# Batch 0's attention: the third tile's queries and keys loaded ahead of w_in, zero products in two waits, and w_in's split inside tiles two and three

## The chip, the core and the metric

One core of a Trainium2 chip runs the whole program. The metric is the device time of one execution in microseconds. A core has TensorE (PE in the profile; its weight loads are shown apart as PEld), VectorE (DVE), ScalarE (ACT), GpSimd (POOL) and SyncE (SP), which here issues nearly all the DMAs. TensorE has two clock levels, 1.2 and 2.4 GHz; the profile shows the granted share, 0.50 or 1.00.

## The reference, cut to what matters

Three layers follow each other. The change touches the start of the first two, for batch 0.

```
# attention, 2 batches, 8 heads, 768 tokens, head 64: chunks of 32 queries see
# 8 memory keys, 16 tokens to the left, their own 32 and 8 to the right
scores = scale * q_c @ k_full.T;  a = exp(scores - max);  a = a / (sum(a) + 1e-9)
x = a @ v_full                                     # tokens x 512
# gated unit
h = gelu(x @ w_in)                                 # 512 x 1024, halves u and v
v_n = (v - mean) / sqrt(var + 1e-6) * g_ln
x1 = x + (u * (w_sg @ v_n + b_sg)) @ w_out
# eight experts, one for each token (with carry-over from the token before)
out = p[e] * (relu(x1 @ w1[e]) @ w2[e])
```

## The kernel before, in words

Tokens are cut into tiles of 128: J = 6 tiles for each of B = 2 batches. Where full precision is wanted, a matrix is split into a high part in a reduced format and the rest (`hi`, `lo`), and `product` (L968) issues three matmuls, hi times hi, hi times lo, lo times hi. ScalarE casts the high part, VectorE subtracts it to get the low one.

**Loads.** SyncE's queue (L293 to L346) issues the loads in the order of its code. `load_att` (L295) brings one tile's queries and keys (768 KB, semaphore `s_qk`) and then its values (512 KB, `s_att`) into one of three buffers; from the fourth tile on it waits until the values product of three tiles before is done (`s_av`). In batch 0 the order is: tiles one and two, the v half of w_in (`load_win`, 1 MB, L329), tile three; then tiles four to six as buffers come free; then the rest of the weights (`load_weights`, L319).

**Attention of batch 0 on TensorE** (L1064 to L1082). 36 products of a 128x128 bf16 tile of zeros (`warm`, NWARM) run while the first keys arrive. Then, for each tile j:

- `scores(j)` (L978): 32 fp32 products, each recorded as two small matmuls, 64 in all;
- `v_product(i, first)` and `v_product(i, second)` (L1040): x times the v half of w_in, two of its four row blocks each, six matmuls of 512 columns; `first` and `second` are halves of K = 4. The first of them waits for all four low parts of w_in (`s_wlo`, K);
- `values(j)` (L1010): 64 small matmuls, probabilities times values;
- `transpose_x(j)` (L1029) and `transpose_prob(j)` (L998): four 128x128 transposes each.

In the loop of L1071 the order is: scores of tile j+1, the second half of v for tile j-2, values of j, the first half of v for j-1, transposes of x of j, transposes of the probabilities of j+1. These orders are written out by hand; each engine runs its own stream in order.

**The other engines.** VectorE takes maximum and difference of the scores (`scores_to_shifted`, L634), the sums (L655), normalises (L666) and makes the low part of x transposed (L676). ScalarE takes exponentials (`probabilities`, L439), copies transposed probabilities (L446), casts x transposed (L454) and copies v out of its bank (`copy_v`, L459). The split of w_in's rows hangs on `attention_chunks` (L284): all four blocks of the v half in tile one (ScalarE `high_weight` L433, after `probabilities(1)`; VectorE `low_weight` L625, after `normalise(0)`), the four blocks of the u half in tile six.

GpSimd writes the constants; the first is `warm` (L351), 128x128 bf16.

```
attention_chunks = [range(K)] + [range(0)] * (J - 2) + [range(K, NWIN)]
...
if b == 0 and i == 0:
    pe.wait_ge(s_wlo, K)
...
mm(ps[:, 7, 0:P], warm[:, :], warm[:, :], start=True, stop=True)
```

Of the kernel before, what the change touches and what calls it, by code (L numbers as in the profile page):

```python
# [5 lines left out]
def build_program(nc, att_in, w_in, w_sg, w_out, w_out_t, g_ln, b_sg, w_gate, w1, w2, x1_dram, out):  # L6

    F32 = mybir.dt.float32
    BF16 = mybir.dt.bfloat16
# [7 lines left out]
    P = 128  # L17
# [5 lines left out]
    K = D // P  # L23
# [24 lines left out]
    with ExitStack() as ctx:  # L48
        def sb(name, shape, dt=F32):
            return ctx.enter_context(nc.sbuf_tensor(name, shape, dt))  # L50
# [19 lines left out]
        mhalf = sb("mhalf", [P, 1])  # L70
        warm = sb("warm", [P, P], BF16)

# [162 lines left out]
        NCONST = 18 + B  # L235
        NWARM = 36
        NFILL = 18
# [45 lines left out]

        attention_chunks = [range(K)] + [range(0)] * (J - 2) + [range(K, NWIN)]  # L284
        norm_chunks = range(NWIN, NWIN + NWSG)
# [8 lines left out]
        def _(sp):  # L294
            def load_att(g):  # L295
                if g >= NATT:
                    sp.wait_ge(s_av, g - NATT + 1)
                n, qk = g % NATT, QW + KW
                sp.dma_start(att[n][:, 0:qk], att_in[g // J, g % J, :, 0:qk]).then_inc(s_qk[n], 16)
                sp.dma_start(att[n][:, qk:ATTW], att_in[g // J, g % J, :, qk:ATTW]).then_inc(s_att[n], 16)  # L300

# [23 lines left out]
            for b in range(B):  # L325
                for g in range(NATT if b else 0, J + (NATT - 1 if b + 1 < B else 0)):
                    load_att(b * J + g)
                    if b == 0 and g == 1:
                        load_win(slice(FU, 2 * FU), s_winv)  # L329
                    if b == 0 and g == J - 1:  # L330
                        load_weights()
                if b == 0:
# [93 lines left out]
        def _(act):  # L426
# [11 lines left out]
            for b in range(B):  # L438
# [39 lines left out]
                for j in range(J):  # L478
                    if j + 1 < J:
                        probabilities(j + 1)  # L480
                    if j >= 2:
                        copy_v(j - 2)
                    if b == 0:
                        for n in attention_chunks[j]:
                            high_weight(n)
                    high_xT(j)
                    if j + 1 < J:
                        copy_probT(j + 1)
# [129 lines left out]
        def _(dve):  # L618
# [14 lines left out]
            for b in range(B):  # L633
# [51 lines left out]
                for j in range(J):  # L685
                    if j + 1 < J:
                        scores_to_shifted(b, j + 1)
                    normalise(j)
                    if b == 0:
                        for n in attention_chunks[j]:  # L690
                            low_weight(n)
                    if j + 1 < J:
                        sums(b, j + 1)
                    low_xT(j)
# [270 lines left out]
        def _(pe):  # L965
            mm = nc.tensor.matmul

            def product(bank, a_hi, a_lo, b_hi, b_lo, first, last, within=None):  # L968
# [6 lines left out]
                return mm(bank, a_lo, b_hi, start=False, stop=last)  # L975

            for b in range(B):
                def scores(b, j):  # L978
# [61 lines left out]
                def v_product(i, ks):  # L1040
                    if ks[0] == 0:
                        pe.wait_ge(s_xT, b * J + i + 1)
                        if i >= 2:
                            pe.wait_ge(s_v, b * NV + i - 1)
                        if b == 0 and i == 0:
                            pe.wait_ge(s_wlo, K)
                    cols = slice(i * P, (i + 1) * P)
# [17 lines left out]
                if b == 0:  # L1065
                    pe.wait_ge(s_warm, 1)
                    for _ in range(NWARM):
                        mm(ps[:, 7, 0:P], warm[:, :], warm[:, :], start=True, stop=True)
                    scores(b, 0)
                    transpose_prob(b, 0)  # L1070
                for j in range(J):  # L1071
                    if j + 1 < J:
# [238 lines left out]
```

## Time and profile before

| what | us |
|---|---|
| median of 3 runs | 435.7 (432.54 to 436.33) |
| the profiled execution, its own time | 435.51 |
| its span, first to last instruction | 433.8 |
| TensorE busy | 408.3 (94% of the span) |
| VectorE busy | 236.4 (55%) |
| ScalarE busy | 191.3 (44%) |

The profiled execution's time is 1.7 us longer than its span. Batch 0's attention lies in the first 52 us of the span. Times in the rows below are microseconds from the span's start. In a timeline, a row gives start, duration, engine, line, operation, what it writes and reads, how many were merged (x64), and in brackets how long the engine was idle before it and what released it; "issue" means that the profile shows nothing that it waited for.

### The profile page before, as it was taken

Reading aid. Unit: us, or ns where it says so; the run is one execution under the profiler, and the core shown is the slowest. Engines: PE = TensorE matmul, PEld = TensorE weight load, DVE = VectorE, ACT = ScalarE, POOL = GpSimd, SP = SyncE. Lnnn points to the kernel's source line nnn. Section 1 sums busy time; section 2 is a strip of 40 time slices with the busy share of each in tenths; the row PEclk is TensorE's granted clock in tenths of the full one; section 3 lists DMA queues with packets and bytes.
Section 4 is the critical chain, followed back from the end, with each engine's and each line's share of the span. In section 5 each row is a group of like instructions: output and inputs, shape, how many; then the busy total and the mean of one; then the engine's idle time right before and its main releaser. Section 6 shows DMA issues by size and latency. Waiting matters only on the chain.

```text
span 433.8 us, 9630 instructions
## 1 busy us (share of the span) xinstructions
PE 408.3 (94%) x3582; PEld 341.0 (79%) x3583; DVE 236.4 (55%) x412; ACT 191.3 (44%) x292; POOL 52.5 (12%) x71
## 2 busy tenths in 40 slices
PE   6479999999989999999998799999999999999992
PEld 5367889998778788999774688888888888888881
DVE  2646569275347625566588927951128283687110
ACT  2323667212214345343424528843258283785330
POOL 2100022000000002100002011210111312212110
PEclk9989999899999999999999999999999999999998
DMA  8739940000437250000764965991117648292110
GB/s 311 274 124 340 401 173 0 2 0 8 164 105 271 93 195 0 2 0 0 264 239 134 354 225 175 328 354 65 48 48 246 222 164 303 78 317 82 48 38 22
DMA packets 23677, 67.42 MB, mean 155 GB/s; under 512 B 1934, under 2 KB 1950, under 8 KB 23648
## 3 DMA queue, kind: packets, MB, share of 16 engines
q1 hardware_dynamic: 21024, 59.38, 38.4%
q0 software_dynamic: 2624, 7.63, 5.0%
q8 instruction: 22, 0.36, 0.3%
q14 instruction: 7, 0.06, 0.0%
HBM read 60.71 MB, written 7.08 MB: 156 GB/s over the span
## 4 chain that ended last, share of the span: by engine, by line
PE 90%; issue 3%; DVE 3%; DMA 1%; ACT 0%; DVEq 0%; POOL 0%; ACTq 0%; POOLq 0%
PE ps L971 25%; PE ps L974 24%; PE ps L975 24%; PE ps L1219 3%; PE ps L993 2%; PE ps L1024 2%; PE ps L1212 2%; PE ps L1006 2%; PE ps L1037 2%; PE ps L1090 1%; PE ps L1089 1%; DMA att<-att_in 1%; DVE experts L622 1%; PE ps L1116 1%; PE ps L1156 1%
## 5 line engine op out<-in xcount | busy, mean ns | idle before, releaser
L622 DVE TENSOR_TENSOR experts<-raw,experts 128x1024 f32 (+1 forms) x64 | 75.0, 1219 | 4.9 <-ACT experts L431 4.9
L431 ACT CAST experts<-raw 128x1024 f32 (+1 forms) x64 | 64.9, 1050 | 9.2 <-DMA raw<-w 6.5
L919 DVE TENSOR_TENSOR hT_lo<-ps,hT_hi 128x512 fp32r<-128x512 f32 x30 | 20.7, 691 | 80.7 <-ACT hT_hi L556 80.7
L971 PE MATMUL ps<-experts,hT_hi 128*128 x120 | 49.2, 410 | 1.2 <-DVE hT_lo L919 1.2
L974 PE MATMUL ps<-experts,xsT_hi 128*128 x120 | 48.1, 401 | 0.0
L971 PE MATMUL ps<-experts,xsT_hi 128*128 x120 | 46.9, 391 | 0.7 <-DVE xsT_lo L787 0.7
L975 PE MATMUL ps<-experts,hT_lo 128*128 x120 | 46.9, 391 | 0.0
L974 PE MATMUL ps<-experts,hT_hi 128*128 x120 | 46.9, 390 | 0.0
L975 PE MATMUL ps<-experts,xsT_lo 128*128 x120 | 46.7, 389 | 0.0
L397 POOL DMA_INDIRECT xs<-x,gidx x17 | 19.7, 1157 | 113.4 <-DMA x<-x_sb 54.6
L974 PE MATMUL ps<-wsg_lo,vn_hi 128*128 128x384 f32 x96 | 32.9, 342 | 0.0
L971 PE MATMUL ps<-wsg_hi,vn_hi 128*128 128x384 f32 x96 | 32.8, 342 | 0.0
L975 PE MATMUL ps<-wsg_hi,vn_lo 128*128 128x384 f32 x96 | 32.8, 341 | 0.0
L412 POOL DMA_INDIRECT out<-y,sidx x15 | 19.0, 1265 | 99.4 <-ACT y L562 99.4
L552 ACT ACTIVATE h_sb<-ps 128x512 f32<-128x512 f32 x30 | 18.0, 599 | 29.1 <-PE ps L975 28.9
L971 PEld LDWEIGHTS ps<-experts,hT_hi 128*128 128x128 f32 x120 | 22.5, 188 | 8.5 <-issue 4.9
L385 POOL TENSOR_TENSOR rstd<-veps,mhalf 128x1 f32<-128x1 f32 x12 | 9.6, 799 | 154.1 <-DVE veps L703 154.1
L518 ACT CAST gT_hi<-gated 128x384 fp32r<-128x384 f32 x16 | 8.2, 514 | 44.3 <-DVE gated L749 44.3
L971 PEld LDWEIGHTS ps<-experts,xsT_hi 128*128 128x128 f32 x120 | 22.5, 188 | 6.0 <-issue 1.2
L556 ACT CAST hT_hi<-ps 128x512 fp32r<-128x512 f32 x30 | 17.6, 588 | 21.6 <-PE ps L1219 21.6
L975 PEld LDWEIGHTS ps<-experts,hT_lo 128*128 128x128 f32 x120 | 22.5, 188 | 4.7
L975 PEld LDWEIGHTS ps<-experts,xsT_lo 128*128 128x128 f32 x120 | 22.6, 188 | 4.2
(197 smaller groups left out, 807.6 us busy)
## 6 DMA issues: line engine op xcount, KB each, us to landing
raw<-w SPq DMA_DIRECT2D x32, 1024.0 KB, 5.9
att<-att_in SPq DMA_DIRECT2D x12, 768.0 KB, 5.0
att<-att_in SPq DMA_DIRECT2D x12, 512.0 KB, 6.7
x<-x_sb SPq DMA_DIRECT2D x12, 256.0 KB, 2.4
wsg_f<-w_sg SPq DMA_DIRECT2D x1, 2304.0 KB, 13.1
win_f<-w_in SPq DMA_DIRECT2D x2, 1024.0 KB, 8.5
wout_f<-w_out SPq DMA_DIRECT2D x1, 1024.0 KB, 15.2
woutT<-w_out_t SPq DMA_DIRECT2D x1, 1024.0 KB, 11.2
```

What stands on the lines that cost most here:

```text
L385: nc.gpsimd.tensor_tensor(rstd[:, j:j + 1], veps[:, j:j + 1], mhalf[:, :], ALU.pow).then_inc(s_rstd, 1)
L397: pool.indirect_dma_start(out=xs[t % 2][:, :], out_offset=None, in_=x1_dram[:, :], in_offset=bass.IndirectOffsetOnAxis(ap=gidx[:, t:t + 1] ...
L412: pool.indirect_dma_start(out=out, out_offset=bass.IndirectOffsetOnAxis(ap=sidx[:, t:t + 1], axis=0), in_=y_sb[t % 2][:, :], in_offset=Non ...
L431: nc.scalar.copy(experts[:, ds(slot + place(c), CH)], raw[:, c * CH:(c + 1) * CH]).then_inc(s_hi, 1)
L552: nc.scalar.activation(h_sb[:, n * BANK:(n + 1) * BANK], ps[:, 1 + n, :], ACT.Relu).then_inc(s_relu, 1)
L556: nc.scalar.copy(hT_hi[:, n * (KF // 2):(n + 1) * (KF // 2), :], ps[:, 3 + n, :].rearrange("p (k t) -> p k t", k=KF // 2)).then_inc(s_hT_h ...
L622: nc.vector.tensor_tensor(experts[:, ds(slot + (place(c) + MAT // 2), CH)], raw[:, c * CH:(c + 1) * CH], experts[:, ds(slot + place(c), CH ...
L919: v.tensor_tensor(hT_lo[:, ks, :], ps[:, 3 + n, :].rearrange("p (k t) -> p k t", k=KF // 2), hT_hi[:, ks, :], ALU.subtract).then_inc(s_hT, 1)
L971: mm(bank, a_hi, b_hi, start=first, stop=False)
L974: mm(bank, a_hi, b_lo, start=False, stop=False)
L975: return mm(bank, a_lo, b_hi, start=False, stop=last)
L1219: last = nc.tensor.transpose(ps[:, 3 + n, k * P:(k + 1) * P], h_sb[:, f * P:(f + 1) * P], ident[:, :])
```

## The change

TensorE's zero products become fp32 and wider: one call, `zeros(n)`, multiplies the 128x128 tile `warm` by n copies of itself, n*128 columns, into the bank of `transpose_x`. Ten blocks stand ahead of the first scores (in place of 36 bf16 products), eight between the first scores and the first transposes, two behind the first values. On SyncE's queue the third tile's queries and keys are issued ahead of w_in's v half, its values behind it. The v half's four row blocks are split two in tile two's turn and two in tile three's; on VectorE ahead of `normalise` in tile three, on ScalarE ahead of `copy_v`. `v_product(0, first)` waits for two low parts, `v_product(0, second)` for four. On TensorE tiles one and two are written out ahead of the loop: `v_product(0, first)` now stands behind tile three's transposed probabilities; from tile three on the loop is as it was.

```diff
--- before.py
+++ after.py
@@ -68,7 +68,7 @@
         r_no = sb("r_no", [P, R])
         p_no = sb("p_no", [P, 1])
         mhalf = sb("mhalf", [P, 1])
-        warm = sb("warm", [P, P], BF16)
+        warm = sb("warm", [P, P])
 
 
         ARENA = 192
@@ -233,7 +233,6 @@
         s_out = [sem("s_out0"), sem("s_out1")]
 
         NCONST = 18 + B
-        NWARM = 36
         NFILL = 18
 
 
@@ -281,7 +280,7 @@
         NWEIGHT = len(weight_chunks)
 
 
-        attention_chunks = [range(K)] + [range(0)] * (J - 2) + [range(K, NWIN)]
+        attention_chunks = [range(0), range(K // 2), range(K // 2, K)] + [range(0)] * (J - 4) + [range(K, NWIN)]
         norm_chunks = range(NWIN, NWIN + NWSG)
 
         def place(c):
@@ -292,12 +291,21 @@
 
         @block.sync
         def _(sp):
-            def load_att(g):
+            QK = QW + KW
+
+            def load_qk(g):
                 if g >= NATT:
                     sp.wait_ge(s_av, g - NATT + 1)
-                n, qk = g % NATT, QW + KW
-                sp.dma_start(att[n][:, 0:qk], att_in[g // J, g % J, :, 0:qk]).then_inc(s_qk[n], 16)
-                sp.dma_start(att[n][:, qk:ATTW], att_in[g // J, g % J, :, qk:ATTW]).then_inc(s_att[n], 16)
+                sp.dma_start(att[g % NATT][:, 0:QK], att_in[g // J, g % J, :, 0:QK]).then_inc(s_qk[g % NATT], 16)
+
+            def load_v(g):
+                if g >= NATT:
+                    sp.wait_ge(s_av, g - NATT + 1)
+                sp.dma_start(att[g % NATT][:, QK:ATTW], att_in[g // J, g % J, :, QK:ATTW]).then_inc(s_att[g % NATT], 16)
+
+            def load_att(g):
+                load_qk(g)
+                load_v(g)
 
             def load_raw(e, parts):
                 for n in parts:
@@ -323,12 +331,20 @@
                 sp.dma_start(bsg_sb[:, :], b_sg).then_inc(s_bsg, 16)
 
             for b in range(B):
-                for g in range(NATT if b else 0, J + (NATT - 1 if b + 1 < B else 0)):
-                    load_att(b * J + g)
-                    if b == 0 and g == 1:
-                        load_win(slice(FU, 2 * FU), s_winv)
-                    if b == 0 and g == J - 1:
-                        load_weights()
+                if b == 0:
+                    load_att(0)
+                    load_att(1)
+                    load_qk(2)
+                    load_win(slice(FU, 2 * FU), s_winv)
+                    load_v(2)
+                    for g in range(NATT, J):
+                        load_att(g)
+                    load_weights()
+                    load_att(J)
+                    load_att(J + 1)
+                else:
+                    for g in range(NATT, J):
+                        load_att(b * J + g)
                 if b == 0:
                     sp.wait_ge(s_x, J)
                     sp.dma_start(woutT[:, :, :], w_out_t.rearrange("(k p) n -> p k n", p=P)).then_inc(s_woutT, 16)
@@ -478,11 +494,11 @@
                 for j in range(J):
                     if j + 1 < J:
                         probabilities(j + 1)
-                    if j >= 2:
-                        copy_v(j - 2)
                     if b == 0:
                         for n in attention_chunks[j]:
                             high_weight(n)
+                    if j >= 2:
+                        copy_v(j - 2)
                     high_xT(j)
                     if j + 1 < J:
                         copy_probT(j + 1)
@@ -685,8 +701,11 @@
                 for j in range(J):
                     if j + 1 < J:
                         scores_to_shifted(b, j + 1)
+                    if b == 0 and j == 2:
+                        for n in attention_chunks[j]:
+                            low_weight(n)
                     normalise(j)
-                    if b == 0:
+                    if b == 0 and j != 2:
                         for n in attention_chunks[j]:
                             low_weight(n)
                     if j + 1 < J:
@@ -974,6 +993,10 @@
                 mm(bank, a_hi, b_lo, start=False, stop=False)
                 return mm(bank, a_lo, b_hi, start=False, stop=last)
 
+            def zeros(blocks):
+                mm(ps[:, X_T, 0:blocks * P], warm[:, :], warm[:, :].unsqueeze(1).to_broadcast([P, blocks, P]),
+                   start=True, stop=True)
+
             for b in range(B):
                 def scores(b, j):
 
@@ -1042,8 +1065,8 @@
                         pe.wait_ge(s_xT, b * J + i + 1)
                         if i >= 2:
                             pe.wait_ge(s_v, b * NV + i - 1)
-                        if b == 0 and i == 0:
-                            pe.wait_ge(s_wlo, K)
+                    if b == 0 and i == 0:
+                        pe.wait_ge(s_wlo, ks[-1] + 1)
                     cols = slice(i * P, (i + 1) * P)
                     for k in ks:
                         last = product(unit_bank(i), xT_hi[:, k, cols], xT_lo[:, k, cols],
@@ -1064,11 +1087,24 @@
                 first, second = range(K // 2), range(K // 2, K)
                 if b == 0:
                     pe.wait_ge(s_warm, 1)
-                    for _ in range(NWARM):
-                        mm(ps[:, 7, 0:P], warm[:, :], warm[:, :], start=True, stop=True)
+                    zeros(4)
+                    zeros(4)
+                    zeros(2)
                     scores(b, 0)
+                    zeros(4)
+                    zeros(4)
                     transpose_prob(b, 0)
-                for j in range(J):
+                    scores(b, 1)
+                    values(0)
+                    zeros(2)
+                    transpose_x(0)
+                    transpose_prob(b, 1)
+                    scores(b, 2)
+                    values(1)
+                    transpose_x(1)
+                    transpose_prob(b, 2)
+                    v_product(0, first)
+                for j in range(0 if b else 2, J):
                     if j + 1 < J:
                         scores(b, j + 1)
                     if j >= 2:
```

## Rows read from the trace of the kernel before

**Rows 1.** The page's part 4: the chain that ended last, by engine.

```profile
PE 90%; issue 3%; DVE 3%; DMA 1%; ACT 0%; DVEq 0%; POOL 0%; ACTq 0%; POOLq 0%
```

**Rows 2.** Timeline of TensorE, 0 to 75 us: start, duration, what [idle before].

```profile
1.06 4.02 PE L1068 MATMUL ps<-warm 128*128 128x128 bf16 x36 [1.06 <-POOL warm L351]
5.29 1.18 PE L993 MATMUL ps<-att 64*32 64x64 f32 x64 [0.21 <-DMA att<-att_in]
8.99 1.09 PE L1006 MATMUL ps<-ident,prob 128*128 128x128 f32 x4 [2.52 <-ACT prob L444]
...
15.30 0.45 PE L1024 MATMUL ps<-att,probT 64*32 64x64 f32 x11 [3.35 <-issue]
...
18.47 1.17 PE L993 MATMUL ps<-att 64*32 64x64 f32 x63
...
23.03 0.41 PE L1024 MATMUL ps<-att,probT 64*32 64x64 f32 x20 [2.75 <-issue]
...
27.43 0.86 PE L993 MATMUL ps<-att 64*32 64x64 f32 x64
...
31.22 0.68 PE L1024 MATMUL ps<-att,probT 64*32 64x64 f32 x43 [0.99 <-issue]
...
33.75 0.60 PE L1006 MATMUL ps<-ident,prob 128*128 128x128 f32 x4
...
41.50 0.35 PE L993 MATMUL ps<-att 64*32 64x64 f32 x17 [0.86 <-issue]
```

**Rows 3.** DMA queues in 12.9:13.0, 20.5:20.6, 28.7:28.8, 45.35:45.45, in this order: packets, MB, share.

```profile
q8 instruction: 1, 0.02, 67.2%
...
q8 instruction: 1, 0.02, 58.2%
...
q8 instruction: 1, 0.02, 61.0%
...
q8 instruction: 1, 0.02, 69.1%
```

**Rows 4.** Busy us (and instructions) of each engine by stretch, granted clock, DMA share, GB/s.

```profile
15.30:20.30 5.00, 4.15 (x127) 3.34 (x126) 4.37 (x9) 1.32 (x3) 0.00 (x0) 1.00 0.70 235
...
24.00:27.40 3.40, 3.40 (x13) 2.61 (x11) 1.19 (x5) 0.59 (x1) 0.00 (x0) 0.50 0.87 277
```

**Rows 5.** The chain in order of time: start, us, what.

```profile
24.94 0.43 PE ps L974
...
28.72 0.23 PE ps L974
```

**Rows 6.** DMAs issued in 2.8:3.5 and 3.5:4.1: KB, us to landing; SyncE's issue.

```profile
win_f<-w_in SPq DMA_DIRECT2D x1, 1024.0 KB, 9.5
...
att<-att_in SPq DMA_DIRECT2D x1, 768.0 KB, 11.9
...
3.59 0.55 SPq L299 DMA_DIRECT2D att<-att_in  x1
```

**Rows 7.** Timeline of TensorE around its other fp32 products, 216.2 to 216.9 us.

```profile
216.31 0.38 PE L1179 MATMUL ps<-ident,small 128*1 128x128 f32 x2
216.52 0.38 PE L1180 MATMUL ps<-ident,small 128*1 128x128 f32 x2
```

**Rows 8.** Timeline of VectorE and ScalarE, 0 to 75 us.

```profile
13.29 2.16 ACT L436 CAST win_hi<-win_f 128x512 fp32r<-128x512 f32 x4
15.82 0.69 DVE L672 TENSOR_TENSOR x_sb<-ps,rinv 128x512 f32<-128x512 f32 x1 [3.10 <-PE ps L1024]
16.43 2.49 DVE L628 TENSOR_TENSOR win_lo<-win_f,win_hi 128x512 fp32r<-128x512 f32 x4
28.33 0.69 DVE L647 TENSOR_REDUCE rmax<-ps 128x8 f32<-128x512 f32 x1 [0.26 <-PE ps L993]
29.78 0.63 ACT L444 ACTIVATE prob<-shifted 128x512 f32<-128x512 f32 x1 [1.65 <-DVE shifted L651]
```

## The prediction

> **What bounds the kernel now.** I read the chain that ended last first: TensorE is 90% of it [rows 1], so what TensorE loses anywhere comes out at the end, and what the other engines lose costs nothing until TensorE waits. Next the timeline of TensorE over batch 0's attention, the only stage that the change touches [rows 2]. There its largest gaps are no semaphore waits. In the middle of runs of 64 equal small matmuls, where nothing is waited for, it stands still for 3.35, 2.75, 0.99 and 0.86 us, ending at 15.30, 23.03, 31.22 and 41.50, each marked "issue". In each of the first three stretches the DMA view shows one packet on the queue named "instruction": at 12.9, 20.5 and 28.7, that is 2.4, 2.5 and 2.5 us before TensorE goes on [rows 3]. Between the first two stalls lie 127 matmuls and 126 weight loads [rows 4]; with the three semaphore instructions that the code has there, 256 instructions. I read the stalls as TensorE waiting for its own next block of 256 instructions, whose fetch stands behind the loads of queries, keys, values and w_in. The fetch that ended at 31.22 can't have been asked for before the block ahead of it began at 23.03, so it took 8.2 us; the one before it 7.7.
>
> The Trainium skill ("Runtime: NRT & Kernel Launch", Instruction fetch mechanics) says that instructions come in blocks of 256 and that crossing into the next costs one queue bump, "mostly hidden". The block size agrees with rows 4; "hidden" doesn't hold here by rows 2. Where it held, the stalls would have another cause and the second rival below would be the forecast.
>
> Two more things are read from rows 2. TensorE runs at its lower level early: four transposes take 1.09 us at 8.99 and 0.60 at 33.75, and 24.0 to 27.4 has a granted clock of 0.50 (1.2 instead of 2.4 GHz), after the 2.75 us of standing still [rows 4]. One product of 512 columns then goes at 0.43 instead of 0.23 us [rows 5]. And tile three's scores can't start before its queries and keys, issued at 3.59, land 11.9 us later at 15.5 [rows 6].
>
> **The change, part by part.**
>
> *The head.* 36 warm-up matmuls of 4.02 us go. In their place stand ten 128-column blocks of fp32 zeros; an fp32 product of 128 columns is two matmuls, 0.21 us at the upper level [rows 7], so an estimate of 0.43 at the lower and 4.3 us in all: TensorE is free at 5.35 instead of 5.1, and the first keys arrive at 5.29 [rows 2]. Cost 0 to 0.1, I take 0.
>
> *Zeros in the waits.* Eight blocks between the first scores and the first transposes: 1.7 us at the upper level, 3.4 at the lower, in a wait of 2.52. That is 0, or 0.9 later. Two blocks (0.4 to 0.9) lie in the wait for VectorE's first normalise. I take 0: by the next part both lie ahead of a wait that ends later. What they can give is the upper level from the first transposes on, and that is covered by the same wait.
>
> *Queries and keys of tile three before w_in.* They move past 1 MB of SP's queue, which took 9.5 us to land from 2.88; they would land near 12.5, w_in near 15.5 (the place of the other), values as before. Tile three's scores then wait for no data. Without w_in's split ahead of it, tile one's normalise (0.69 us, [rows 8]) and transposes end near 13.6. So scores could start at 13.6 instead of 18.47 [rows 2].
>
> *Where the instruction blocks now end.* 72 instructions go and 24 come (six zero products, two matmuls and two weight loads each), so every block ends 48 instructions, 24 matmuls, further on, in an order in which w_in's first products also stand later. Counted through the new order, the first stall falls behind the first few matmuls of tile three's scores. Its fetch is asked for when TensorE's queue passes the block before: that end moves from inside the first scores (before 6.5) into the second scores, behind the first softmax (9.4). So the request leaves 3 us later. Bounds for its way: the shortest such wait under load here is 3.9 us plus 2.4 (41.50 to the packet at 45.4, rows 2 and 3), the longest 9.2 (6.1, inside the first scores, to 15.30). That gives 15.7 to 18.6; I widen the lower end to 15. The middle, 16.8, is my value for the moment R at which tile three's scores go on. The stall isn't removed: it moves behind the point to which the new order had brought TensorE, and 1.7 of the 4.9 us remain as gain.
>
> *From R to tile four's scores.* Scores 1.0, maximum and subtraction 1.45 (28.33 to 29.78), normalise 0.7, transposes of x and of probabilities 0.9 each at the lower level: 21.8. w_in's first half is ready at the same time: exponentials 0.63 and two of the casts (2.16/4 each) and one subtraction (2.49/4) behind the shifted scores of 19.25 [rows 8]. Six products at 0.43 or 0.23, I take 2.0: 23.8; scores of tile four 0.95. They end at t = 24.75, against 28.3 before: 3.5 us earlier.
>
> *The new wait.* w_in's second half is cast and subtracted in tile three's turn, behind the exponentials of tile four on ScalarE and behind the maximum and subtraction of tile four on VectorE. The product that needs it now stands right behind tile four's scores, and tile three's values stand behind that product. From t: 1.45 + 0.63 + two casts 1.1 + one subtraction 0.65 + hand-overs 0.1 = 3.9 us in which TensorE stands still; before, the product followed the scores at once. Then six products, 1.4 us at the upper and 2.6 at the lower level (after an idle stretch like that of 20.3 to 23.0 the clock was down; I take 2.2), values 1.0: tile three's values end at t + 7.1 = 31.85, against 31.9 (31.22 + 0.68). The gain is spent: 0.05.
>
> *Behind it.* Before, the clock was up from 27.4 on; now it is down for some us after the new idle stretch: 0.8 us more (0 to 2.5). The stall of 0.86 at 41.50 goes, since its block ends later, at the start of tile five's values, where it is worth 0 to 0.6. The next block end moves into tile six's values; 256 instructions take some 5 us there and a fetch 3.9 + 2.4 under the weight loads: 1.2 us uncovered (0 to 2), where nothing showed before. Together -0.86 + 0.3 + 1.2 = +0.6. The order of ScalarE's w_in casts and copies in tile six changes by 1.4 us for a copy that tile six's product needs only 7 us later: 0. From there on everything shifts with TensorE.
>
> **Sum.** -0.05 + 0.8 + 0.6 = +1.35 us on the profiled execution's 435.5 (span 433.8 and 1.7 around it), which stands 0.2 below the median of the runs shown: 436.9.
>
> **The rivals.**
> 1. *The waits for instructions shorten.* If the moved fetch took the shortest time (R = 15) and the clock stayed up through the waits, tile four's scores would end near 22 and tile three's values at 22 + 6.2 = 28.2: 3.7 us earlier; with the 0.86 kept, 431. For it: the zeros fill two waits, and 256 instructions on from 31.22, near 36.6, no stall stands. Against: the loads of tile four now start 4 us earlier, on top of that fetch, and the clock fell after 2.75 us of standing still.
> 2. *The stalls aren't fetches,* or are hidden (the rule above): scores of tile three at 13.6, tile four's end at 20.5, values of tile three at 26.7, 5.2 us earlier: 430.3. Against: three packets, each the same 2.4 to 2.5 us before TensorE goes on.
> 3. *Slower: the wait for w_in's second half decides.* It costs 3.9 us at one place whatever happens ahead of it, and pays nothing back unless tile four's scores end before 24.8, 3.5 us earlier than now. With R at 18.6, as late as today, and products at the lower level on both sides (0.6 and 0.4 more), values end at 34.7, 2.8 later; with 0.8 and 1.4 behind it 440.5. For it: no row shows a fetch under these loads that took less than 6.3 us. Against: the request may leave earlier than I count.
>
> **How the numbers follow.** Forecast (a change of -1.5 to +3.5 us) 0.58; rival 1 0.15, rival 2 0.07, rival 3 0.20. A measurement of this kernel can tell about 1%, 4.4 us, from no change. Faster by over that: half of rival 1 and nearly all of rival 2, with a little cut for the later stalls, 0.12. Slower by over that: most of rival 3, 0.17. Within: 0.71. The range takes in the forecast, the upper part of rival 1 and rival 3 up to its price: 432.3 to 441.
>
> **What would show it.** Right: a stall marked "issue" of 2 us or more inside tile three's scores, ending between 15 and 18.6; none at 41.5; an idle stretch of some 3.9 us before w_in's third product, ended by the subtraction that makes win_lo; tile four's scores 2 to 5 us earlier, tile three's values within 2 us of 31.9; a small stall in tile six's values. Wrong: no stall in tile three's scores (then rival 2), a stall elsewhere of 3 us, or the clock at its upper level from 7 us through 40 (then faster).

## The result and the profile after

| | before | after |
|---|---|---|
| median (lowest to highest), 11 runs each | 435.7 us (431.47 to 439.66) | 442.25 us (438.25 to 444.95) |
| the profiled execution, its span | 435.51, 433.8 | 444.85, 443.1 |
| TensorE busy | 408.3 us | 412.9 us |

The ratio is 1.015 (1.0094 to 1.0206): 1.5% slower. The forecast was 436.9, no change to be measured, with a range up to 441; both are wrong. Here and below, an execution more than 1.5% above its kernel's fastest is left out of a ratio, so the medians and the extremes stand beside it.

The chain by engine looks as before [rows 1]: TensorE 89% of it, "issue" 3%. The timeline of TensorE in the kernel after, 0 to 75 us (start, duration, what, and the idle time before it):

```profile
1.06 4.49 PE L997 MATMUL ps<-warm 128*128 128x512 f32 x6 [1.06 <-POOL warm L367]
5.48 0.86 PE L1016 MATMUL ps<-att 64*32 64x64 f32 x64
6.26 1.98 PE L997 MATMUL ps<-warm 128*128 128x512 f32 x4
8.85 0.63 PE L1029 MATMUL ps<-ident,prob 128*128 128x128 f32 x4 [0.60 <-ACT prob L460]
...
15.10 0.91 PE L1016 MATMUL ps<-att 64*32 64x64 f32 x56 [1.33 <-issue]
...
18.22 0.90 PE L1060 MATMUL ps<-ident,x_sb 128*128 128x128 f32 x3 [1.25 <-DVE x_sb L688]
20.78 0.37 PE L1060 MATMUL ps<-ident,x_sb 128*128 128x128 f32 x1 [1.65 <-issue]
...
24.50 1.18 PE L1016 MATMUL ps<-att 64*32 64x64 f32 x64
29.68 0.80 PE L990 MATMUL ps<-win_hi,xT_hi 128*128 128x512 f32 x1 [4.01 <-DVE win_lo L644]
...
32.54 0.86 PE L1047 MATMUL ps<-att,probT 64*32 64x64 f32 x64
33.33 0.50 PE L990 MATMUL ps<-win_hi,xT_hi 128*128 128x512 f32 x1
...
44.29 0.84 PE L1047 MATMUL ps<-att,probT 64*32 64x64 f32 x63 [0.26 <-issue]
```

Against [rows 2]: the stalls inside runs of small matmuls are still there, at other places. 3.35 us ending at 15.30 became 1.33 at 15.10; 2.75 at 23.03 became 1.65 at 20.78; those at 31.22 and 41.50 are gone. In their place stands the 4.01 us for w_in's second half. Tile three's values end at 33.3 instead of 31.9. A block end lies 127 matmuls behind the first stall: the 60 scores, 64 values and 3 transposes between 15.10 and 20.78 are just that. Counted over TensorE's whole stream (matmuls, weight loads, semaphore and register instructions), every stall marked "issue" of over 0.2 us in both profiles stands behind 449 instructions or a whole number of 256 more: 449, 705, 961 and 1473 before, 449, 705, 1473, 1729, 3265 and 3521 after.

In this pair of profiles all this is worth 2 us, not 9. I took the same instruction in both timelines and subtracted the starts. The first product behind batch 0's attention starts at 54.04 instead of 52.13: 1.9 later. Until 132 us the distance stays there. Then, in batch 1's attention, which the diff doesn't touch, it goes from 1.9 to 5.6 and on to 8.2 within 13 us. The timeline of the kernel after, 126 to 148 us:

```profile
129.91 0.85 PE L1047 MATMUL ps<-att,probT 64*32 64x64 f32 x64
...
132.95 0.86 PE L1016 MATMUL ps<-att 64*32 64x64 f32 x64
133.75 0.66 PE L1047 MATMUL ps<-att,probT 64*32 64x64 f32 x41
138.02 0.42 PE L1047 MATMUL ps<-att,probT 64*32 64x64 f32 x23 [3.62 <-issue]
138.38 0.80 PE L990 MATMUL ps<-win_hi,xT_hi 128*128 128x512 f32 x1
...
145.95 0.69 PE L1047 MATMUL ps<-att,probT 64*32 64x64 f32 x45 [0.74 <-issue]
146.58 0.50 PE L990 MATMUL ps<-win_hi,xT_hi 128*128 128x512 f32 x1
```

The same stretch in the kernel before, where the 64 matmuls of tile two's values (131.82) run unbroken:

```profile
127.98 0.85 PE L1024 MATMUL ps<-att,probT 64*32 64x64 f32 x64
...
131.02 0.86 PE L993 MATMUL ps<-att 64*32 64x64 f32 x64
131.82 0.99 PE L1024 MATMUL ps<-att,probT 64*32 64x64 f32 x64
132.74 0.50 PE L971 MATMUL ps<-win_hi,xT_hi 128*128 128x512 f32 x1
...
138.39 0.50 PE L971 MATMUL ps<-win_hi,xT_hi 128*128 128x512 f32 x1
```

The matched starts give the price: 138.38 against 132.74 is 5.6 (3.7 more than the 1.9 before it, the stall); 146.58 against 138.39 is 8.2. Of the further 2.5, the windows show where some 1.6 come from: the clock falls behind the standing still. Busy us of each engine (and instructions), granted clock, DMA share and GB/s by stretch, kernel after, in the head and in batch 1:

```profile
29.20:32.60 3.40, 2.92 (x14) 1.88 (x19) 0.43 (x1) 0.00 (x0) 0.00 (x0) 0.50 0.00 0
138.40:141.80 3.40, 3.40 (x13) 2.71 (x11) 1.66 (x4) 0.00 (x0) 0.00 (x0) 0.50 0.61 211
```

Both stretches follow 3.6 to 4 us without matmuls and are at 1.2 GHz; six products take 2.7 us there instead of 1.5. Most of the rest is the second stall, 0.74. So batch 1's attention costs 6.3 us up to there, the head 1.9, and 1.1 comes later: some 0.4 in batch 1's last scores and the rest behind 235 us in small waits (for hT_lo and for the gather of xs), which differ between executions of any kernel here. The head's 1.9 depends on the pair: in the second profiles shown further down, batch 0's attention ends at 50.04 before and 54.93 after, so the four differences lie between 1.9 and 4.9.

Why there? Between the stalls of 138.02 and 145.95 lie 126 matmuls and their weight loads: again one block of 256 instructions. Counted 256 back from 138.02, the block began at 130.39, inside the values of 129.91. I take it that the next block is asked for about then. SyncE's timeline says what else was asked for at that moment: tile four's queries and keys, then its values, 1.25 MB, kernel after:

```profile
130.79 0.33 SPq L299 DMA_DIRECT2D att<-att_in  x1
131.16 0.43 SPq L304 DMA_DIRECT2D att<-att_in  x1
```

and the DMA queues of the kernel after (packets, MB, share) have an instruction packet in 12.6 to 12.7, in 18.35 to 18.45 and in 135.7 to 135.8, in this order, each 2.2 to 2.5 us before TensorE goes on:

```profile
q8 instruction: 1, 0.02, 68.4%
...
q8 instruction: 1, 0.02, 67.0%
...
q8 instruction: 1, 0.02, 60.2%
```

So the load was issued 0.40 us after the block's beginning, and the packet came 5.4 us after it, with the end of the load: DMAs move 287 GB/s from 130.40 to 135.90 and 6 in the two us behind that. In the kernel before the block began at 128.16, the load was issued 0.70 us later (128.86), and the packet passed at 129.8, 1.7 after the block's beginning: nothing is seen of it. The change has 48 TensorE instructions fewer, so every later block end has moved 24 matmuls along the program, to the end of the kernel. That is the theory the experiments are to test: the loss is a moved block end in a stage that nobody edited, made dear by a load that is issued at the same moment. Its rivals: the loss lies in the head (w_in's second half and the lower clock behind it); or the zeros or the moved load cost it.

### The profile page after: what moved, and what is told of

Its sections match the earlier page's. It is cut to its first block, busy times and chain, and to the rows that moved or that the text cites. A ratio compares the mean times of both kernels' runs of the same rounds, so it can differ in the third digit from the quotient of the medians.

```text
span 443.1 us, 9582 instructions
## 1 busy us (share of the span) xinstructions
PE 412.9 (93%) x3558; PEld 340.7 (77%) x3559; DVE 236.6 (53%) x412; ACT 191.0 (43%) x292; POOL 52.5 (12%) x71
## 4 chain that ended last, share of the span: by engine, by line
PE 89%; DVE 4%; issue 3%; DMA 2%; ACT 1%; POOL 0%; DVEq 0%; POOLq 0%; ACTq 0%
PE ps L990 25%; PE ps L993 24%; PE ps L994 24%; PE ps L1255 3%; PE ps L1016 2%; PE ps L1047 2%; PE ps L1248 2%; PE ps L1060 2%; PE ps L1029 1%; PE ps L1126 1%; PE ps L1125 1%; DMA xs<-x,gidx 1%; PE ps L997 1%; DVE experts L638 1%; DVE rmax L663 1%
## 5 line engine op out<-in xcount | busy, mean ns | idle before, releaser
L990 PE MATMUL ps<-win_hi,xT_hi 128*128 128x512 f32 x48 | 22.4, 467 | 4.0 <-DVE win_lo L644 4.0
```

What stands on the lines that cost most here:

```text
L990: mm(bank, a_hi, b_hi, start=first, stop=False)
```

## The experiments

Each kernel is the changed one with the edit shown, unless said otherwise. "Before" is the median of the kernel before beside it, on the same chip.

**48 instructions put back.** 24 small products behind batch 0's attention, so that later blocks end where they did:

```diff
                 v_product(J - 2, second)
+                if b == 0:
+                    for _ in range(24):
+                        mm(ps[:, PROB_T, 0:16], ones[:, :], ones[:, 0:16], start=True, stop=True)
```

> The changed kernel with 24 small bf16 products (48 instructions) added behind batch 0's attention, so that every later block of 256 TensorE instructions ends where it did before the change. Theory A (the change's 48 fewer instructions moved a block end in batch 1's attention to just ahead of a load, and the 3.6 us stall there and the lower clock behind it are most of the loss): no stall marked issue over 1 us between 120 and 160 us, and a time some 5 to 6 us below the changed kernel, 436 to 438, about 1.5 to 2 us above the kernel before. Rival B (what is lost behind 130 us comes with the loads or with chance, not with where blocks end): the stall stays, time within 1.5 us of 442.

Measured: 439.92 (437.28 to 441.37, 10 runs) beside 436.07; ratio 1.008 (1.004 to 1.0121). The timeline has the added products at 0.6 us, and tile two's values of batch 1 unbroken:

```profile
55.18 0.76 PE L1121 MATMUL ps<-ones 128*128 128x16 bf16 x24
55.79 0.42 PE L990 MATMUL ps<-xT_hi,win_hi 128*128 128x384 f32 x1
...
135.53 0.99 PE L1047 MATMUL ps<-att,probT 64*32 64x64 f32 x64
```

The stall goes, as the theory wants. By the medians, 2.3 us of the 6.5 come back (442.25 to 439.92). The time is 2 us above what was expected: this execution's head cost more (55.79 less 0.6 against 52.13 is 3.1, with the lower clock from 28.3 to 35.1), and 3.6 us of waits for h_sb stand behind 230 us where the kernel before has 1.0. With the block ends back, the change still loses 0.8%.

**The kernel before with 48 instructions fewer.** Nothing else of the change:

```diff
-        NWARM = 36
+        NWARM = 12
...
-                        mm(ps[:, 7, 0:P], warm[:, :], warm[:, :], start=True, stop=True)
+                        mm(ps[:, 7, 0:3 * P], warm[:, :], warm[:, :].unsqueeze(1).to_broadcast([P, 3, P]), start=True, stop=True)
```

> The kernel before, with its 36 warm-up products of 128 columns made 12 of 384: the same columns, 48 instructions fewer, nothing else of the change. Theory A: batch 1's attention shows the changed kernel's stall of 3 to 4 us in tile two's values, and the time is 3 to 6 us above the kernel before; in batch 0 the stalls move 24 matmuls further on. Rival B: no stall there, time within 1.5 us of the kernel before.

Five times: 430.92, 431.14, 432.22, 439.33, 440.38, beside 436.07; the ratio is 0.9899 (0.9815 to 0.9984). The expected time, 3 to 6 us above, is missed: three of the five are 4 to 5 us below. The profiled execution is the one of 439.33, and its timeline has the changed kernel's stall, in the code of before:

```profile
128.50 0.66 PE L1024 MATMUL ps<-att,probT 64*32 64x64 f32 x41
132.74 0.42 PE L1024 MATMUL ps<-att,probT 64*32 64x64 f32 x23 [3.58 <-issue]
```

Same place to the matmul (41 and 23), same size. So neither the zeros nor the loads' order nor w_in's split makes it: the count of instructions does. It also does not come every time: block 125.15, load 0.39 later, packet 5.3 after the block here. That the three low times are executions without the stall is argued from the gap of 7 us; they have no profile. The same edit moves the block ends in batch 0 too: its attention ends at 48.77, where the two profiles of the kernel before have 52.13 and 50.04. So fewer instructions aren't a loss in themselves: here the head gains 1.3 to 3.4 us, and only the two long executions, one of them profiled with the stall, lose.

**The changed kernel again**, no edit.

> The changed kernel once more, for a second profile. A2: either the stall in tile two's values of batch 1 is there (3 to 4 us) and the time is 442 or more, or it isn't and the time is 438 to 440. Another theory: the time doesn't go with the stall.

444.46. The stall is at the same matmul, 3.63 us:

```profile
137.38 0.57 PE L1047 MATMUL ps<-att,probT 64*32 64x64 f32 x23 [3.63 <-issue]
```

**w_in's second half split in tile two's turn**, behind what that turn has to do for attention; ScalarE and VectorE alike:

```diff
-                    if b == 0:
+                    if b == 0 and j != 2:
                         for n in attention_chunks[j]:
                             high_weight(n)
...
                     if j + 1 < J:
                         copy_probT(j + 1)
+                    if b == 0 and j == 1:
+                        for n in attention_chunks[2]:
+                            high_weight(n)
...
-                    if b == 0 and j == 2:
-                        for n in attention_chunks[j]:
-                            low_weight(n)
                     normalise(j)
...
                     low_xT(j)
+                    if b == 0 and j == 1:
+                        for n in attention_chunks[2]:
+                            low_weight(n)
```

> The changed kernel with w_in's second half cast and subtracted at the end of tile two's turn, ahead of tile four's exponentials and maximum, in place of behind them. Theory A: TensorE's wait of 4.0 us for win_lo behind tile four's scores goes to under 0.5, and with the clock kept up tile three's values end 4 to 6 us earlier than the changed kernel's 33.4; the time falls by 3 to 5 us, to 437 to 439, as the later stall stays. Rival C (the wait covers something else, such as values or a block of instructions that is late as well): TensorE waits elsewhere there and the time falls by under 1.5 us.

Measured: 438.0 (432.02 to 441.4, 10 runs) beside 436.07; 1.0019 (0.9963 to 1.0074). Two times are near 432, eight from 437 on. The profile, of 432.34, has no wait for w_in's second half: tile three's values start at 27.17 instead of 32.54, with only the six products between them and tile four's scores, and tile two's values of batch 1 run through:

```profile
24.71 0.93 PE L1019 MATMUL ps<-att 64*32 64x64 f32 x64
27.17 0.86 PE L1050 MATMUL ps<-att,probT 64*32 64x64 f32 x64
...
129.18 0.86 PE L1050 MATMUL ps<-att,probT 64*32 64x64 f32 x64
```

So the head's 4 us wait was the schedule's own, and it is to be had back: batch 0's attention ends at 49.50 instead of 54.04, and the median is 4.3 us below the changed kernel's. Here the load was issued 0.40 us after the block's beginning too, yet the packet came at 1.15: at this distance the fetch sometimes goes ahead of the load.

**Both edits together.**

> Both edits: the early split of w_in's second half and the 48 added instructions behind batch 0's attention. Theory A: the two gains add, 431.5 to 434, 2 to 4 us below the kernel before. Rival: one of them is hidden behind the other, and the time is not below the kernel before.

433.46 (431.38 to 435.86, 10 runs), one group of times, beside 436.07; the ratio is 0.9997 (0.9952 to 1.0043), not to be told from before, though its median is 2.6 us lower. With the block ends put back the times of 437 to 441 that the split alone has are gone. The four kernels together, by their medians: 442.25 as changed, 439.92 with the block ends back, 438.0 with the early split, 433.46 with both. The split is worth 4.3 or 6.5 us, the block ends 2.3 or 4.5.

**Batch 1's loads held back**, so that the fetch goes ahead of them: tiles four to six wait until a tile is normalised.

```diff
                     sp.wait_ge(s_av, g - NATT + 1)
+                if g >= J + NATT:
+                    sp.wait_ge(s_x, g - NATT + 1)
```

> The changed kernel; in batch 1 the loads of tiles four to six are issued 0.9 us later, behind the normalise of the tile that frees the buffer and no longer behind its values. Nothing is added on TensorE, so its blocks end where the change puts them. Theory A2 (the fetch of the next block loses the race against a load issued within 0.5 us of it, and then stands behind all 1.25 MB): no stall of over 1 us in tile two's values of batch 1, the upper group of times (442 to 445) goes, median 438.5 to 440. Rival D (a fetch is slow there whatever is issued): the stall stays at 3 to 4 us, median 441.5 to 443.

442.22 (441.3 to 443.09, 4 runs) beside 435.14; 1.0173 (1.0118 to 1.0229). A miss: the stall is halved, not gone. The block began at 131.25, the load was issued 1.56 us later, the packet came 3.2 us after the block. It passed while most of the load was still to come: from 134.5 to 137.5 DMAs moved 343 GB/s.

```profile
137.24 0.42 PE L1049 MATMUL ps<-att,probT 64*32 64x64 f32 x23 [1.97 <-issue]
```

With the early split as well:

> The same with the early split of w_in's second half. A2: 431.5 to 434, with no time over 437; 2 to 4 us below the kernel before, without the 0.6 us of padding. Rival D: two groups of times as the early split alone had, 432 and 437 to 441.

435.95 (432.66 to 440.45, 10 runs) beside 435.14, 0.9978 (0.9938 to 1.0018), two times over 437; the stall is 2.26 at 134.2, the load 1.55 and the packet 3.5 us behind the block. The same miss twice: a load 1.55 us behind the block's beginning still delays its fetch, or something else does.

**The loads held back further**, behind the next tile's transposes, to settle that; the waits that it makes for the loads themselves are accepted.

```diff
+                if g >= J + NATT:
+                    sp.wait_ge(s_xT_ps, g - NATT + 2)
```

> The changed kernel with batch 1's loads of tiles four to six issued only behind the next tile's transposes, some 5 us later. If the fetch of the block in tile two's values stands behind these loads: its packet comes 1.1 to 1.7 us after the block before it begins, and there is no stall in those values (a wait for tile four's queries and keys takes its place, 2 to 4 us). If it is slow there for another reason (the stores of x1, or chance): packet 3 us or later and a stall of 1.5 us or more in the values.

458.38, a single run. The timeline shows tile two's values unbroken, and the first of three waits of about 4 us that the late loads cost:

```profile
136.88 0.86 PE L1049 MATMUL ps<-att,probT 64*32 64x64 f32 x64
...
144.32 0.91 PE L1018 MATMUL ps<-att 64*32 64x64 f32 x64 [4.12 <-DMA att<-att_in]
```

The block began at 133.53 and the packet passed at 134.67, 1.14 us later, with no load near. With the same block end as in the changed kernel, the fetch takes 1.1 us alone and 5.4 behind the load. That fits a load that delays it, but one profile doesn't show it: the early split had 1.15 us with the load at its old place.

**The zeros cut to nine columns**, one instruction each as before:

```diff
-                mm(ps[:, X_T, 0:blocks * P], warm[:, :], warm[:, :].unsqueeze(1).to_broadcast([P, blocks, P]),
-                   start=True, stop=True)
+                mm(ps[:, X_T, 0:9], warm[:, :], warm[:, 0:9], start=True, stop=True)
```

> The changed kernel with its six zero products cut to nine columns each: the same 24 instructions, almost none of the columns. If the zeros are worth nothing, as predicted (what they give lies ahead of the wait for the block of instructions in tile three's scores): early transposes at the lower level, tile three's scores still go on near 15 us, time within 1.5 us of the changed kernel's 442. If they carry the head: scores of tile three 1.5 us or more later, time 1.5 to 3 us above 442.

444.54 (441.94 to 448.28, 4 runs), 1.0242 (1.0179 to 1.0304). The zeros' work is gone, and the first transposes wait 1.56 instead of 0.60; tile three's scores then go on at 16.07 instead of 15.10, and its values start half a us earlier than with the zeros. Batch 1's stall is there, 3.62 us at 136.65, in the fastest of the four:

```profile
9.16 1.09 PE L1028 MATMUL ps<-ident,prob 128*128 128x128 f32 x4 [1.56 <-ACT prob L460]
...
16.07 1.06 PE L1015 MATMUL ps<-att 64*32 64x64 f32 x59 [0.21 <-issue]
...
31.99 1.18 PE L1046 MATMUL ps<-att,probT 64*32 64x64 f32 x64
...
136.65 0.65 PE L1046 MATMUL ps<-att,probT 64*32 64x64 f32 x23 [3.62 <-issue]
```

**w_in ahead of tile three's queries and keys again:**

```diff
-                    load_qk(2)
                     load_win(slice(FU, 2 * FU), s_winv)
+                    load_qk(2)
```

> The changed kernel with w_in's v half issued ahead of tile three's queries and keys again, as before the change. If the wait for the block of instructions covers the move: tile three's scores, now held by their data to 15.5, go on 0.4 to 1 us later than in the changed kernel, time within 1.5 us of 442. If the move is worth what the order suggests: 2 us or more later, time 444 or more.

444.29 (439.24 to 445.77, 4 runs), 1.0218 (1.0161 to 1.0276). Tile three's scores start at 15.52, waiting for their data; with the moved load they went on at 15.10, waiting for instructions. Tile three's values start at 31.88 against 32.54:

```profile
15.52 1.06 PE L1016 MATMUL ps<-att 64*32 64x64 f32 x64 [1.50 <-DMA att<-att_in]
...
31.88 1.18 PE L1047 MATMUL ps<-att,probT 64*32 64x64 f32 x64
```

In these two profiles zeros and load change the start of tile three's values by 0.7 us at most, and batch 0's attention ends within 0.2 us of the changed kernel's. Their medians lie 2 us above the changed kernel's, where the expectations had put zeros and load that matter; from four runs each that spread over 6 us, it stays open whether either part is worth something elsewhere.

**The kernel before again**, no edit.

> The kernel before once more, for a second profile: its times spread over 430 to 440, so one of its own stalls should come and go as well. A2: where its time is 436 or more, one of the stalls in batch 0 or 1 is longer than in the first profile, where it is below 433 one is absent. Another theory: the stalls are the same and the clock alone differs.

435.52, the time of the profile above. Its batch 0 stalls stand at the same instructions, but with other sizes: none at the first place, then 2.52, 0.74 and 1.75 us. Its attention ends 2.1 us earlier; behind 230 us it waits 3.1 for h_sb instead of 1.0. So the places of these stalls stay and their sizes change from one execution to the next; and the forecast's starting point, one profile, had a head 2.1 us longer than this one. Batch 1's attention has no stall here either.

**The early split, and the 48 instructions put where TensorE waits anyway**, ahead of tile two's transposes, instead of behind the attention (the wait keeps the bank free):

```diff
                     values(1)
+                    pe.wait_ge(s_xT, 1)
+                    for _ in range(24):
+                        mm(ps[:, X_T, 0:16], ones[:, :], ones[:, 0:16], start=True, stop=True)
                     transpose_x(1)
```

> The early split of w_in's second half, and the 48 added instructions placed in TensorE's wait for tile two's normalise, where they cost nothing. Expected: one group of times, 431 to 435.5, median near 433, 0.5 us below the same with the instructions behind the attention, and 2 to 3 us below the kernel before. If the block end that now falls among the added instructions costs more: 434 to 436, no gain over the kernel before.

431.83 (429.49 to 434.49, 12 runs) beside 435.56; 0.9922 (0.9886 to 0.9958): 0.8% below before, and below the changed kernel. The second stall of the head now falls among the added products:

```profile
20.91 0.70 PE L1109 MATMUL ps<-ones 128*128 128x16 bf16 x20 [3.31 <-issue]
...
25.57 0.86 PE L1019 MATMUL ps<-att 64*32 64x64 f32 x64
27.95 0.86 PE L1050 MATMUL ps<-att,probT 64*32 64x64 f32 x64
```

The distances between block's beginning, load and packet in batch 1, from the profiles:

| kernel | load issued after | packet after | stall in tile two's values |
|---|---|---|---|
| before | 0.70 | 1.7 | none |
| before again | 0.68 | 1.6 | none |
| put back | 0.69 | 1.65 | none |
| both edits | 0.70 | 1.54 | none |
| early split, 48 in the wait | 0.68 | 1.5 | none |
| after, and again | 0.40 | 5.4, 5.5 | 3.62, 3.63 |
| before, 48 fewer | 0.39 | 5.3 | 3.58 |
| zeros of nine columns | 0.38 | 5.3 | 3.62 |
| early split | 0.40 | 1.15 | none |
| w_in first | 0.4 | 1.13 | none |
| loads held back | 1.56, 1.55 | 3.2, 3.5 | 1.97, 2.26 |
| held back further | over 4 | 1.14 | none |

With the block end of before, none of five profiles has the stall; with the moved one and the load at 0.4 us, four of six have it. In all four the packet passes with the end of the load: DMAs move 287 or 288 GB/s up to 5.5 us behind the block's beginning and 2 to 6 in the two us after. The distance itself doesn't decide: at 0.4 it goes one way or the other, and with the zeros cut, the load 0.70 us behind the next block's beginning (136.65) came with a packet after 5.36. The rows at 1.55 don't fit an order of asking alone. So the count makes the stall possible; why the fetch is late in one execution and not in the next is not shown.

## Why the prediction was wrong, step by step

**The step that failed** is under *Behind it*: "From there on everything shifts with TensorE." The prediction counted where the blocks of 256 instructions now end, priced it in batch 0 and stopped there, though 48 instructions move every later block end as well. One of them meets a load in batch 1's attention, and there the profiled execution loses 6.3 us that the forecast lacks; its 9.3 are 1.9 + 6.3 + 1.1. That the count makes the stall is shown by the same stall from the count alone, and by its absence from all five profiles with the count of before. That the load makes the fetch late is argued, from the packet that passes with the load's end and from the fetch of 1.1 us with no load near. That the median is 6.5 and not 9.3 above fits executions without the stall: the changed kernel's eleven times lie from 438.25 to 439.92 (five) and from 442.25 up (six). That these are the two outcomes is argued from four profiles with the stall of over 3.5 us, all of the slower executions of their kernel but one (441.94, the fastest of four), and from the two at 0.4 us without it (432.34 and 439.24, the second lowest of ten and the lowest of four). With the block ends put back, the ten times, 437.28 to 441.37, lie about the lower five.

**The second step that failed** is the head, under *From R to tile four's scores* and in the *Sum*: it was to cost nothing up to tile three's values (-0.05) and 1.35 us in all. With the block ends back the median still stands 3.9 us above before, and the early split takes 6.5 from that. So by the medians the moved block ends account for 2.3 of the 6.5 us, and the larger part is the head, above all the wait for w_in's second half. With the block ends back the time, 439.92, is inside the range and still 3 us above the forecast.

*The head.* Ten blocks of zeros took 4.49 us where 4.3 was estimated, and TensorE was 0.2 late for the first scores; covered, as said.

*Zeros in the waits.* The wait of 2.52 [rows 2] is filled to 0.60 and the first transposes run at 2.4 GHz (0.63 us instead of 1.09). That it pays nothing in the head is borne out: without them tile three's values come no later.

*Queries and keys ahead.* Right: tile three's scores wait for no data, but for instructions, and so the load's move brings them forward by 0.4 us.

*Where the blocks end; R.* The stall moved inside the first scores of tile three (4 of them ahead of it, 60 behind). R was 15.10, in the range of 15 to 18.6 and 1.7 ahead of the value taken: the fetch was asked for late but delayed less. The bounds were read too narrowly: the trace before has a packet at 32.33, 1.1 us behind the block that begins at 31.22, with a load issued at 31.93.

*From R to tile four's scores.* 25.7 instead of 24.75. Two terms were missed. The next block ends 127 matmuls later, on tile two's last transpose, 1.65 us, which the same count would have placed. And the six products ran wholly at the lower level, 2.8 instead of 2.0. They outweigh R's 1.7.

*The new wait.* 4.01 where 3.9 was worked out, ended by the subtraction that makes win_lo. The terms were right, and the experiment that splits early shows that it was the schedule's to avoid. The products behind it took 2.8 instead of 2.2, so tile three's values end at 33.3 instead of 31.85.

*Behind it.* The 0.86 at 41.50 is gone as said; 0.26 stands in tile five's values (0 to 0.6 was the bound) and 0.80 in tile six's (1.2). In this profile the clock was back up with tile three's values (0.86 us) and the 0.8 for it was not paid; in the second one, and with 48 instructions put back, these values took 1.18 and the clock stayed down to about 35. Together the head is 1.9 us later in this pair and up to 4.9 in the others, where +1.35 was forecast from a profile whose own head was the longer of two.

*The rivals.* Rivals 1 and 2 are out: the stalls stayed, each with its packet. Rival 3 names a price near the result (440.5). In the profiled pair its place holds 1.9 of the 9.3 us, and its R of 18.6 didn't come. But its condition held: tile four's scores ended at 25.7, not before 24.8, and the wait paid nothing back. With the block ends put back, 439.92 is close to its price, so for the head it was the better account, by partly other terms. The range ended at 441, since no rival asked what a moved block end does outside the stage that the change touches.

The row that told against "everything shifts" was there: every stall of batch 0 sits at a block end with a load under way [rows 2, 3], and batch 1's attention has the same loads, with none of these stalls before. What a block end 24 matmuls further on does there, no step of the prediction asked.

The Trainium skill ("DMA: Bandwidth & Descriptors", Queues, rings and completion order) says that each DMA engine goes round the queue rows that have work, a packet at a time. By that a fetch would wait for a packet of the load and not for the load; here it came 5.3 to 5.5 us after its block's beginning in four profiles with the load issued 0.4 us behind that, which doesn't agree, and 1.13 and 1.15 in two others, which does.

## What to carry to other kernels

Adding or removing instructions on TensorE moved every block end behind them here, also in loops that the edit doesn't touch; count them through the whole program, and look in the trace at what stands at each new block end, a large load above all. A change of schedule is best compared with the instruction count held fixed (small products in a wait do), or its own worth can't be told from that of the moved blocks. A split of the same work into two halves paid here once the second half wasn't queued behind the next tile's work (433.46 against 439.92). And one profile is a thin base for a forecast: two of the same kernel and the same time differed by 2.1 us in the stage that the change touches.

## What the runs showed of the hardware

- TensorE's stalls without a semaphore stand 256 instructions apart, or a multiple of that, in the kernel before and in the changed one, those with a packet shown here 2.2 to 2.5 us behind it. Their size changes between executions: 3.35 and none, 2.75 and 2.52, 0.99 and 0.74, 0.86 and 1.75 us at the same four places of the kernel before.
- With the block end moved by 24 matmuls, the fetch in batch 1 took 5.3 to 5.5 us in four profiles and 1.13 and 1.15 in two, the load being issued 0.4 us behind the block's beginning in all six; at the old place it took 1.5 to 1.7 in five profiles.
- A load issued 1.55 us behind the block's beginning still went with a packet 3.2 to 3.5 us behind it, where 1.1 to 1.7 is the undisturbed time. Why is not known. The block's beginning on TensorE isn't exactly the moment of asking: in the changed kernel's products of 384 columns a packet passes at 66.7, 3.5 us ahead of the counted beginning (70.26).
- After standing still for 3.6 to 4 us TensorE was at 1.2 GHz (granted clock 0.50 in 29.20 to 32.60 and in 138.40 to 141.80); in batch 1 that added some 1.6 us to the stall of 3.62.
